# The 1e-9 of the attention's row sums, added on VectorE in front of the reciprocal or on ScalarE behind the exponentials

## The diff under test

ScalarE no longer adds 1e-9 to the row sums; VectorE does so directly in front of its reciprocal, waiting for the exponentials itself, and then for its own addition. `s_rplus` is counted by VectorE.

```diff
         @block.scalar
         def _(act):
-            for s_x in (s_exp, s_oc, s_rplus, s_ta):
+            for s_x in (s_exp, s_oc, s_ta):
                 act.sem_inc(s_x, FROM)
...
                 ins.then_inc(s_exp, 1)
-                if two_steps(n, a, lead) == 0:
-                    return
-                act.wait_ge(s_exp, FROM + place(n, a) + 1)
-                sums = rsum[:, a + 1 - two_steps(n, a, lead):a + 1, :]
-                act.activation(sums, sums, ACT.Copy, bias=1e-9).then_inc(s_rplus, two_steps(n, a, lead))
...
         @block.vector
         def _(dve):
-            for s_x in (s_acc, s_neg, s_u):
+            for s_x in (s_acc, s_neg, s_u, s_rplus):
                 dve.sem_inc(s_x, FROM)
...
                 dve.wait_ge(s_norm, FROM + place(n, a) - ATT + 1)
+                dve.wait_ge(s_exp, FROM + place(n, a) + 1)
+                steps = slice(a + 1 - two_steps(n, a, lead), a + 1)
+                dve.tensor_scalar(rsum[:, steps, :], rsum[:, steps, :], 1e-9, None,
+                                  ALU.add).then_inc(s_rplus, two_steps(n, a, lead))
                 dve.wait_ge(s_rplus, FROM + place(n, a) + 1)
-                steps = slice(a + 1 - two_steps(n, a, lead), a + 1)
                 dve.reciprocal(rinv[:, steps, :], rsum[:, steps, :]).then_inc(s_rinv, two_steps(n, a, lead))
```

## The computation

```python
def _attn_ref(q, k, v):                     # (4, 8, 576, 64) each
    scores = scale * np.matmul(q, k.transpose(0, 1, 3, 2))
    mask = (rel >= 0) & (rel < 128)
    scores = np.where(mask, scores + bias[None], -1000000000.0)
    scores = scores - np.max(scores, axis=-1, keepdims=True)
    attn = np.exp(scores)
    attn = attn / (np.sum(attn, axis=-1, keepdims=True) + 1e-09)
    return np.matmul(attn, v)

def _moe_ref(x, domain_probs, w1, w2):      # x: 2304 x 512, 4 experts, hidden 1024
    p = domain_probs / (domain_probs.sum(-1, keepdims=True) + 1e-09)
    for e in range(E):
        out += p[:, e:e + 1] * (np.maximum(x @ w1[e], 0.0) @ w2[e])

def reference(...):
    return _moe2_ref(_moe_ref(_attn_ref(q, k, v) as 2304 x 512))   # second layer: 32 slots, 8 experts
```

## Baseline

| | before |
|---|---|
| median of 3 runs | 949.41 us (949.2 to 949.98) |
| profiled execution, its own time | 950.01 us |
| its span in the trace | 948.2 us |
| granted TensorE clock | 0.997 |
| busy TensorE / VectorE / ScalarE / GpSimd | 927.7 / 565.5 / 450.9 / 630.6 us |
| chain that ended last, by engine | PE 87%, POOL 3%, DMA 2%, DVE 2%, ACT 1% |

### One profiled run, no edit

The page is one execution under the profiler, slowest core; times in us unless marked ns, Lnnn a source line. Parts: engine busy times, 40 slices in busy tenths (PEclk is TensorE's granted clock), DMA queues, the critical chain, the costliest instruction groups (busy, mean ns, idle before and its releaser), DMA issues.

```text
span 948.2 us, 18256 instructions
## 1 busy us (share of the span) xinstructions
PE 927.7 (98%) x5997; PEld 782.2 (82%) x5997; DVE 565.5 (60%) x1111; ACT 450.9 (48%) x1018; POOL 630.6 (67%) x566
## 2 busy tenths in 40 slices
PE   8999999999999999999999999999999999999994
PEld 5588888888888888888888888888888989897532
DVE  5876656655656775655655655865656565655702
ACT  5855455445545664544544544654444444433312
POOL 5988676676679796676676679886666667651000
PEclk9999999999999999999999999999999999999998
DMA  7722241241231331331231311213241314147896
GB/s 297 272 85 81 83 147 48 91 141 45 95 138 46 102 133 45 95 139 44 99 133 44 103 56 46 88 67 134 67 133 66 133 66 135 47 153 275 347 394 249
DMA packets 32659, 117.69 MB, mean 124 GB/s; under 512 B 3040, under 2 KB 3168, under 8 KB 32608
## 3 DMA queue, kind: packets, MB, share of 16 engines
q1 hardware_dynamic: 32608, 117.03, 34.4%
HBM read 112.30 MB, written 4.72 MB: 123 GB/s over the span
## 4 chain that ended last, share of the span: by engine, by line
PE 87%; POOL 3%; DMA 2%; DVE 2%; ACT 1%; issue 1%; SPq 0%; DVEq 0%; ACTq 0%; POOLq 0%
PE banks L1557 41%; PE banks L1538 35%; DMA slot_w<-m2w 2%; PE banks L1398 2%; PE banks L1448 1%; PE banks L1461 1%; PE banks L1428 1%; PE banks L1690 1%; PE banks L1502 1%; PE banks L1616 1%; PE banks L1425 1%; POOL h_lo L768 0%; PE banks L1671 0%; POOL pr L717 0%; POOL xT_lo L784 0%
## 5 line engine op out<-in xcount | busy, mean ns | idle before, releaser
L1207 DVE SCALAR_TENSOR_TENSOR acc<-banks,prob,acc 128x512 f32<-128x512 f32 x288 | 215.5, 748 | 201.9 <-PE banks L1557 201.4
L1557 PE MATMUL banks<-w_hi,h_hi 128*128 128x512 f32 x576 | 228.6, 397 | 0.3 <-POOL h_lo L768 0.3
L1557 PE MATMUL banks<-w_hi,h_lo 128*128 128x512 f32 x576 | 228.4, 397 | 0.0
L1557 PE MATMUL banks<-w_lo,h_hi 128*128 128x512 f32 x576 | 227.2, 394 | 0.0
L768 POOL TENSOR_TENSOR h_lo<-c,h_hi 128x384 fp32r<-128x384 f32 x141 | 152.5, 1097 | 106.2 <-ACT c L960 105.9
L748 POOL TENSOR_TENSOR ws_lo<-w_sum,ws_hi 128x1024 fp32r<-128x1024 f32 x47 | 113.5, 2415 | 66.4 <-ACT ws_hi L934 66.4
L958 ACT ACTIVATE h_hi<-c 128x384 fp32r<-128x384 f32 x141 | 73.3, 520 | 152.2 <-PE banks L1557 81.8
L1557 PEld LDWEIGHTS banks<-w_hi,h_lo 128*128 128x128 f32 x576 | 107.9, 187 | 23.4
L1538 PE MATMUL banks<-xT_lo,ws_hi 128*128 128x384 f32 x376 | 126.4, 336 | 0.0
L1538 PE MATMUL banks<-xT_hi,ws_lo 128*128 128x384 f32 x376 | 125.9, 335 | 0.0
L1538 PE MATMUL banks<-xT_hi,ws_hi 128*128 128x384 f32 x376 | 125.8, 335 | 0.0
(11 more groups left out here) (196 smaller groups left out, 1537.4 us busy)
## 6 DMA issues: line engine op xcount, KB each, us to landing
w_raw<-w SPq DMA_DIRECT2D x96, 512.0 KB, 3.7
slot_w<-m2w SPq DMA_DIRECT2D x4, 2048.0 KB, 11.8
early<-m2w SPq DMA_DIRECT2D x12, 512.0 KB, 5.4
early<-m2w SPq DMA_DIRECT2D x3, 2048.0 KB, 12.0
qk_a<-qk_t SPq DMA_DIRECT2D x10, 576.0 KB, 6.2
v_a<-v_n SPq DMA_DIRECT2D x10, 576.0 KB, 7.1
qk_b<-qk_t SPq DMA_DIRECT2D x10, 576.0 KB, 7.7
v_b<-v_n SPq DMA_DIRECT2D x10, 576.0 KB, 5.2
```

The source lines that it names most:

```text
L1207: dve.scalar_tensor_tensor(acc[:, tile, :], ps_y[tt % 2][:, :], prob[:, tile, bass.ds(e, 1)], acc[:, tile, :], ALU.mult, ALU.add).then_inc ...
L1557: ins = pe.matmul(ps_y[tt % 2][:, :], hh[:, f, tt * P:(tt + 1) * P], wp[u % 2][:, f, :], start=m == 0, stop=m == 3 * FT - 1)
```

## Forecast, written ahead of the run

TensorE was taken to set the pace in the expert loops, no engine to be full in the opening. There gain and loss, each under 1 us, nearly cancel: plus 0.2 us, giving 949.6 us, range 948.2 to 951.6.

## On the chip

The edit cost 1.3% of the run time.

| | before | after |
|---|---|---|
| median | 949.38 us (949.2 to 949.98, 4 runs) | 961.44 us (960.96 to 961.82, 4 runs) |
| ratio after/before | | 1.0126, 95% interval 1.0111 to 1.0140 |
| profiled execution, its own time / span | 950.01 / 948.2 us | 961.44 / 959.7 us |
| granted TensorE clock | 0.997 | 0.997 |
| busy TensorE / VectorE / ScalarE / GpSimd | 927.7 / 565.5 / 450.9 / 630.6 us | 929.6 / 593.7 / 441.7 / 628.8 us |

A forecast was written before the change was run, and what follows sets the result against it.

The forecast's parts named there:

- its idle third: Expert loops, 44 steps: a longer VectorE tail is lost in idle time, VectorE working 187.52 of 300 us.
- the price of its neighbour, the reciprocal: Opening attention: VectorE's addition costs about its reciprocal, 0.15 to 0.17 us; with a short wait, 0.25 us a time.
- the reciprocal's results are needed several pieces later: Expert loops: the reason given why a longer VectorE tail costs nothing there; no size of its own.
- The rival: Opening: additions wait for GpSimd operations, half of 14 held by 0.6 us; about 952.5 us; slower by over 0.2%: 0.2.
- The opening, forecast at plus 0.2 us: Opening attention, 14 steps: gain and loss, each under 1 us, nearly cancel, leaving plus 0.2 us.
- the gaps behind the reciprocals: Opening: VectorE idle awaiting TensorE's scores, 0.36 us after the reciprocal at 19.46 us, absorbs most of the addition.
- ScalarE gives nothing back in the loops: Expert loops, 44 steps: a smaller ScalarE tail gains nothing, as TensorE is busy 299.82 of 300 us.

## Afterwards

### Why the prediction was wrong

**The main cause.** A small `tensor_scalar` on VectorE did not run while a GpSimd operation was under way: all 25 of the 58 additions that began within one, with more than 0.2 us of it to run, ended 0.02 to 0.03 us behind its end. Six of the additions met GpSimd's 2.4 us subtraction of the first weights' low part just after it began, and took 2.08 to 2.21 us in place of 0.16. VectorE works in order, so the operation behind, the low part of the hidden tile that TensorE's next product needs, came 2.2 us later; TensorE had about 0.8 us of slack there and lost 1.4 to 1.5 us each time. That is 8.7 us of the 12; about 2 us arose in the opening attention. With the same addition in the same places as a reduction, which took 0.14 to 0.16 us throughout, the kernel took 950.99 us in place of 961.44; with GpSimd's subtraction cut into halves, 954.75 us; with the addition left to ScalarE in the loops, 951.60 us.

The Trainium skill, "SBUF — State Buffer", section "Who interferes with whom", states that VectorE in its two-port modes and GpSimd take a shared port pair in turn, "for the whole instruction", that `tensor_scalar` can enter such a mode, and that `tensor_reduce` on this chip cannot. The traces agree: 2.21 us against 0.14 us within a GpSimd operation of 2.4 us. The port itself is seen in no run here; what is shown is that the form of the addition and the length of GpSimd's operation decide.

**Step by step.**

- That a longer tail on VectorE in the expert loops is lost in its idle third, and so costs nothing there: this is the step that failed. The 44 steps in the loops cost 9.8 us. It took the addition at the price of its neighbour, the reciprocal (0.15 to 0.17 us), and the engine's mean share as slack. The median addition did cost 0.18 us, but six cost 2.1 to 2.2. The reason given, that the reciprocal's results are needed several pieces later, does not hold for their reader: in the kernel before, GpSimd's normalization began 0.08 us behind the reciprocal in 23 of the 44 steps, as at 91.44 us. It holds for TensorE, which reads the normalized tile at least 0.5 us after its end, but this was beside the point: what counted was TensorE's need of the next instruction in VectorE's order, `h_lo`, with about 0.8 us to spare.
- The rival, that the addition waits for a GpSimd operation, was the right mechanism, read from the right row of the trace before (a `tensor_scalar` on 18 columns took 1.10 us while GpSimd ran). It was applied to the opening alone and priced at 952.5 us, with 7 of 14 additions held by 0.6 us; there it came near, with 5 held by 0.1 to 0.6 us, and 951.60 us measured for the change in the opening alone. In the loops GpSimd is busy for 224 of 300 us, with operations of up to 2.4 us, against at most 2.0 in the opening: there the longest holds were to be expected, and the rival was given no price there.
- The opening, forecast at plus 0.2 us, cost 2.2 when changed alone. Up to 24 us, four additions of 0.16 us did cost nothing, as the gaps behind the reciprocals had led to expect; later, with GpSimd at work, some took 0.35, 0.66 and 0.80 us.
- That ScalarE gives nothing back in the loops was right; it gave nothing back anywhere: with no addition on either engine the time was 949.40 us against 949.41.

**What stays open.** With the addition made as a reduction, 1.6 us over the kernel before remain (0.9 to 2.7 by the interval). The one trace of that kernel shows half of this, 0.7 us in the opening and 0.1 in the loops; the two profiled executions lay 0.6 us above (before) and 0.5 us below (reduction) the medians of their kernels, and no run took the rest apart. The held addition differs from the reduction in one thing more: it writes over its own input. Against this as the cause speaks VectorE's `acc<-banks,prob,acc`, which does so too and took 0.72 to 0.75 us in all 288 places of the kernel before, 37 of which began with more than 0.8 us of a GpSimd operation still to run; but it also reads TensorE's output, and no run made the addition into another tile.

### What to carry to other kernels

Before moving a small operation onto VectorE, look for an operation of the same form in the trace and compare its time with GpSimd busy and idle; the price of a neighbour of another form (here a reciprocal or a reduction) need not be its price. Where it can be held, its worst price, as here, is the longest GpSimd operation that can be under way, and the one who pays is whoever needs the next instructions in VectorE's order, so the slack to compare is theirs. An average of idle time over a stage hides this: six places of 58 made nearly three quarters of the loss.

### What the runs showed of the hardware

An operation on two columns per partition was held for the whole rest of a GpSimd operation: 2.21 us for 128x2 elements, against 0.15 to 0.16 with GpSimd idle. The Trainium skill, "Vector Engine (DVE) Microarchitecture Reference", section "5.1 Performance modes — why throughput varies by op and dtype", says that two elements with one source in SBUF still run in the two-port mode, which fits; the mode itself is not visible in a trace. The hold ends with the GpSimd operation under way, even where GpSimd has its next one ready (1.12 us in place of 2.21 with two halves back to back). And the reciprocal, which reads the same row sums and writes a tile of the same size, took 0.18 us at most in all 58 places, whatever GpSimd did: in the kernel before, 23 of them began with more than 0.3 us of a GpSimd operation still to run.
